# Attention scores by row tiles, exponentials in PSUM, and a reordered first chunk in a fused attention and mixture-of-experts kernel

### What is the reference?

```python
scores = scale * q @ k.T                      # 8 heads of 64
masks: head < 4: 0 <= i-j < 32; head >= 4: 0 <= i-j < 128 and (i-j) % 4 == 0
attn = exp(scores - max); attn /= sum + 1e-9
x = attn @ v                                  # (2304, 512)
h = x @ w_in                                  # (2304, 2048)
x2 = (h * tanh(softplus(h))) @ w_out          # (2304, 512)
e = argmax(x2 @ w_gate)                       # 8 experts, one per token
out = softmax_weight * sigmoid(x2 @ w_output_gate)[e] * (relu(x2 @ w1[e]) @ w2[e])
```

### Which lines change?

Six edits:

1. **Scores per head.** The packed k loses its zeros: k of head pair j lies like q, one head in partitions 0 to 63 and the other in 64 to 127. `V_OFF` goes from 704 to 448 columns and `PACK` from 960 to 704. `scores` issues twelve matmuls of 64 rows and 96x128 instead of six of 128 rows and 96x256; the two heads of a pair write to two PSUM banks (`ps_s` becomes two banks, `ps_p` is gone). `turn_probs` writes to columns 256 and up of the same two banks. The masks are stored twice side by side.
2. **Values.** Heads now stand in the order even, even, odd, odd, so two successive heads have the same output partitions.
3. **Exponentials in PSUM.** ScalarE reads `probs` in SBUF and writes to PSUM (`exp_place`: the banks of h in the first chunk, `misc` for group 8, over the scores after that). `normalise` reads PSUM and writes SBUF.
4. **First chunk's order** on TensorE and VectorE; GpSimd instead of VectorE subtracts group 1.
5. **Last chunk by tiles.** `gemm2` signals each row tile of the last step (`last_tile`); ScalarE copies each then; VectorE instead of ScalarE copies the turned rows out; the gate logits of tile 0 go ahead of the turn of tile 2; the rounding of the fourth piece of w1 goes behind the row copies.
6. **First product.** It waits for `xe_hi` alone and takes the products with `xe_lo` last in each half.

```diff
 K_OFF = HG // 2 * QP
-V_OFF = K_OFF + HG * P
+V_OFF = K_OFF + HG // 2 * P
 PACK = V_OFF + HG * DH
+T_OFF = HG // 2 * P
...
-        ps_s = ctx.enter_context(nc.psum_tensor("ps_s", [P, HG, P], F32))
-        ps_p = ctx.enter_context(nc.psum_tensor("ps_p", [P, 512], F32))
+        ps_s = ctx.enter_context(nc.psum_tensor("ps_s", [P, 2, 512], F32))
...
+        def exp_place(G):
+            if G < NG:
+                return ps_h[G % 2][0:QP, :].rearrange("q (o n) -> q o n", o=2)
+            if G == NG:
+                return misc[0:QP, :].rearrange("q (o n) -> q o n", o=2)
+            return ps_s[0:QP, :, 0:T_OFF]
...
                     for q, k in ((hi, hi), (hi, lo), (lo, hi)):
-                        mm = pe.matmul(ps_s[0:QP, 2 * pair:2 * pair + 2, :], q[:, pair * QP:(pair + 1) * QP],
-                                       k[:, K_OFF + 2 * pair * P:K_OFF + 2 * (pair + 1) * P].rearrange("d (h k) -> d h k", h=2),
-                                       start=(q is hi and k is hi), stop=(q is lo), skip_group_check=True)
+                        for odd in range(2):
+                            d = slice(odd * DH, (odd + 1) * DH)
+                            mm = pe.matmul(ps_s[0:QP, odd, pair * P:(pair + 1) * P], q[d, pair * QP:(pair + 1) * QP],
+                                           k[d, K_OFF + pair * P:K_OFF + (pair + 1) * P],
+                                           start=(q is hi and k is hi), stop=(q is lo), skip_group_check=True)
...
                 for h in range(HG):
-                    at, j = h % 2 * DH, h // 2
+                    at, j = h // 2 * DH, h % 2
...
-            for G in range(NG):
-                turn_probs(G)
+            for G in range(NG + 1):
+                if G > 0:
+                    if G > 2:
+                        pe.wait_ge(xlo_done, G - 2)
+                    values(G - 1, acc[(G - 1) % 2])
                 if G + 2 <= NG:
                     scores(G + 2)
-                if G >= 2:
-                    pe.wait_ge(xlo_done, G - 1)
-                values(G, acc[G % 2])
+                if G < NG:
+                    turn_probs(G)
...
-            for t in range(NT):
-                turn_rows(last, t, spare[t])
+            turn_rows(last, 0, spare[0])
+            turn_rows(last, 1, spare[1])
             pe.wait_ge(g_done, NCHUNK * NF)
-            gate_logits(last, ps_h[0])
+            gate_logits(last, ps_h[0], [0])
+            turn_rows(last, 2, spare[2])
+            gate_logits(last, ps_h[0], [1, 2])
...
             def first_product(t, parity):
-                pe.wait_ge(xe_ready, t + 2)
+                pe.wait_ge(xe_hi_done, t + 1)
                 for half in range(2):
-                    for k in range(KD):
-                        o = parity * SET * PIECE + k * PIECE + half * 512
-                        for x, w in ((xe_hi, w_hi), (xe_hi, w_lo), (xe_lo, w_hi)):
+                    for x, w in ((xe_hi, w_hi), (xe_hi, w_lo), (xe_lo, w_hi)):
+                        if half == 0 and x is xe_lo:
+                            pe.wait_ge(xe_ready, t + 2)
+                        for k in range(KD):
+                            o = parity * SET * PIECE + k * PIECE + half * 512
...
-                    ins = nc.scalar.activation(p[:, h, :], p[:, h, :], ACT.Exp, bias=neg_max[:, r, h:h + 1],
+                    ins = nc.scalar.activation(e[:, h // 2, h % 2 * P:(h % 2 + 1) * P], p[:, h, :], ACT.Exp, bias=neg_max[:, r, h:h + 1],
                                                accum_out=sums[:, r, h:h + 1])
...
-                act.wait_ge(gemm2_done, NF * (c + 1))
+                if c == last:
+                    act.wait_ge(last_tile, t + 1)
+                else:
+                    act.wait_ge(gemm2_done, NF * (c + 1))
...
-                nc.vector.tensor_tensor(probs_place(G), probs_place(G),
+                nc.vector.tensor_tensor(probs_place(G), exp_place(G).rearrange("q (o j) k -> q o j k", j=HG // 2),
                                         rsum[:, r, :].unsqueeze(2).to_broadcast([QP, HG, P]), ALU.mult
                                         ).then_inc(weights_ready, 1)
...
             for G in range(NG):
-                copy_probsT(G)
-                if G + 2 <= NG:
-                    mask_scores(G + 2)
-                normalise(G + 1)
-                split_x(G, acc[G % 2])
+                if G > 0:
+                    copy_probsT(G - 1)
+                if G + 1 < NG:
+                    mask_scores(G + 1)
+                normalise(G)
+                if G > 0:
+                    split_x(G - 1, acc[(G - 1) % 2])
+            copy_probsT(NG - 1)
+            mask_scores(NG)
+            split_x(NG - 1, acc[(NG - 1) % 2])
+            normalise(NG)
...
             make_g(NCHUNK * NF - 1)
+            for t, bank in enumerate(spare_banks):
+                dve.wait_ge(rows_turned, NT * last + t + 1)
+                nc.vector.tensor_copy(x2T[:, :, t * P:(t + 1) * P], bank[:, :].rearrange("p (k n) -> p k n", k=KD)
+                                      ).then_inc(x2T_ready, 1)
...
-            pool.wait_ge(qk_lo_done, 2)
+            pool.wait_ge(qk_lo_done, 1)
+            subtract_qk(1)
```

More of the change, by code:

```diff
@@ L397, in turn_rows, with gate_logits @@
                 mm.then_inc(rows_turned, 1)
-            def gate_logits(c, bank):
-                for t in range(NT):
+            def gate_logits(c, bank, tiles=range(NT)):
+                for t in tiles:
                     pe.wait_ge(x2T_ready, NT * c + t + 1)
@@ L550, in split_mlp, with w1_hi @@
                 nc.scalar.activation(w_hi[:, at], w_loaded[:, at], ACT.Copy).then_inc(w_rounded, 1)
-            def w1_hi(e):
-                for q in range(KD):
+            def w1_hi(e, pieces=range(KD)):
+                for q in pieces:
                     act.wait_ge(w1_staged[q], 16 * e + 16)
@@ L1119, in _constants @@
     ends = S // DIL - CHUNK // DIL
[L1120 removed]
+    masks = np.stack([np.tile(np.where(m, 0.0, MASKED), HG // 2) for m in
                       (seen & (c >= WINDOW), seen & ((p < ends) | (c >= WINDOW + ends)), seen)]).astype(np.float32)
```

55 lines of the change are left out of this document (29 added, 26 removed).

### Where does the old version spend its time?

The page is one execution under the profiler, slowest core; times in us unless marked ns, Lnnn a source line. Parts: engine busy times, 40 slices in busy tenths (PEclk is TensorE's granted clock), DMA queues, the critical chain, the costliest instruction groups (busy, mean ns, idle before and its releaser), DMA issues.

```text
span 860.1 us, 13127 instructions
## 1 busy us (share of the span) xinstructions
PE 797.4 (93%) x4386; PEld 681.4 (79%) x4387; DVE 554.2 (64%) x1091; ACT 427.6 (50%) x994; POOL 330.4 (38%) x234
## 2 busy tenths in 40 slices
PE   4679999999999999999999999938999999999995
PEld 3568888888889878888888899836888888888884
DVE  4766666658666766677667433454776767957852
ACT  6549877666667567646775664642211132132000
POOL 4538873324333333324333322354043251353200
PEclk9999999999999999999999999978999999999998
DMA  8851111112111211112100300226653536635110
GB/s 328 301 183 47 46 47 47 46 46 84 46 46 47 75 54 47 46 39 77 51 33 1 136 1 1 94 92 223 242 164 105 206 109 210 212 112 189 49 38 24
DMA packets 33458, 84.89 MB, mean 99 GB/s; under 512 B 3744, under 2 KB 4544, under 8 KB 33408
## 3 DMA queue, kind: packets, MB, share of 16 engines
q1 hardware_dynamic: 18064, 42.52, 15.0%
q10 hardware_dynamic: 12224, 31.46, 10.6%
q0 software_dynamic: 3120, 10.26, 3.1%
HBM read 71.86 MB, written 12.37 MB: 98 GB/s over the span
## 4 chain that ended last, share of the span: by engine, by line
PE 83%; DVE 8%; ACT 4%; issue 2%; DMA 1%; POOL 1%; SPq 0%; DVEq 0%; POOLq 0%; ACTq 0%
PE ps_h L373 22%; PE acc L388 19%; PE ps_h L488 14%; PE acc L507 14%; PE ps_s L340 5%; DVE probs L717 3%; PE ps_p L350 3%; PE misc L357 2%; PE acc L496 2%; PE misc L403 2%; DVE u_sb L745 1%; PE misc L479 1%; ACT probs L595 1%; PE misc L396 1%; DVE neg_max L709 1%
## 5 line engine op out<-in xcount | busy, mean ns | idle before, releaser
L1010 POOL TENSOR_TENSOR g_lo<-u_sb,g_hi 128x384 fp32r<-128x384 f32 x96 | 97.3, 1013 | 282.2 <-DVE g_hi L756 282.1
L373 PE MATMUL ps_h<-xT_hi,w_hi 128*128 128x384 f32 x384 | 133.4, 347 | 2.6 <-DVE xT_lo L739 2.6
L606 ACT ACTIVATE u_sb<-u_sb 128x384 f32<-128x384 f32 x96 | 50.3, 524 | 165.7 <-DVE u_sb L745 163.9
L373 PE MATMUL ps_h<-xT_hi,w_lo 128*128 128x384 f32 x384 | 129.8, 338 | 0.0
L373 PE MATMUL ps_h<-xT_lo,w_hi 128*128 128x384 f32 x384 | 129.7, 338 | 0.0
L388 PE MATMUL acc<-w_hi,g_hi 128*128 128x512 f32 x288 | 116.0, 403 | 3.0 <-ACT rows L618 2.1
L388 PE MATMUL acc<-w_hi,g_lo 128*128 128x512 f32 x288 | 114.8, 399 | 0.0
L388 PE MATMUL acc<-w_lo,g_hi 128*128 128x512 f32 x288 | 114.1, 396 | 0.0
L745 DVE TENSOR_SCALAR u_sb<-ps_h 128x384 f32<-128x384 f32 x96 | 53.4, 556 | 85.0 <-PE ps_h L373 85.0
L1047 POOL TENSOR_TENSOR w_lo<-stage,w_hi 128x1024 f32 (+1 forms) x32 | 75.7, 2394 | 35.2 <-ACT w_hi L556 25.6
L556 ACT ACTIVATE w_hi<-stage 128x1024 f32 (+1 forms) x32 | 31.6, 1048 | 110.3 <-issue 92.2
(11 more groups left out here) (163 smaller groups left out, 1722.4 us busy)
## 6 DMA issues: line engine op xcount, KB each, us to landing
stage<-in_pack SPq DMA_DIRECT2D x44, 480.0 KB, 3.4
stage<-in_w ACTq DMA_DIRECT2D x32, 512.0 KB, 4.5
stage_w<-in_w ACTq DMA_DIRECT2D x28, 512.0 KB, 4.2
x_row<-dispatched_x SPq DMA_DIRECT2D x22, 258.0 KB
w_loaded<-in_w_in SPq DMA_DIRECT2D x8, 512.0 KB, 8.3
w_loaded<-in_w_out SPq DMA_DIRECT2D x8, 512.0 KB, 5.9
dispatched_x<-x2T SPq DMA_DIRECT2D x8, 258.0 KB, 5.1
stage_w<-in_w SPq DMA_DIRECT2D x4, 512.0 KB, 6.6
```

Of the source, the lines that this page charges most:

```text
L373: mm = pe.matmul(ps_h[f % 2][:, 0:CHUNK], w[:, o:o + P], x[:, c % 2, k, :], start=(k == 0 and w is w_hi and x is xT_hi), stop=(k == KD - 1 ...
L606: nc.scalar.activation(u, u, ACT.Exp).then_inc(u_ready, 1)
L1010: nc.gpsimd.tensor_tensor(g_lo[:, n % RING, :], u_sb[:, n % RING, :], g_hi[:, n % RING, :].bitcast(F32), ALU.subtract).then_inc(g_lo_done, 1)
```

### How fast was the old version?

| | |
|---|---|
| median of 3 runs | 864.37 us |
| the profiled execution, its span | 861.87 us, 860.1 us |
| TensorE busy with matmuls | 797.4 us, 93% |
| VectorE, ScalarE, GpSimd busy | 554.2, 427.6, 330.4 us |
| first chunk's attention | 0 to 52.3 us |
| rounds | 52.3 to 561.6 us |
| handover and experts | 561.6 to 860.1 us |

### Faster or slower?

New time over old: 0.9725, so faster.

The changed kernel takes 840.62 us (median of 4 runs, 840.25 to 843.80) where the kernel before takes 865.06 (4 runs, 863.96 to 866.39). The ratio is 0.9725, with a 95% interval of 0.9696 to 0.9754. The profiled execution took 840.94 us, its span is 839.1.

What follows compares the result with a forecast made beforehand. TensorE held 83% of the span, with VectorE's normalisation waits in later rounds and loop latency in the first chunk. Terms -9.8 - 6.2 + 0 - 7.4 - 2.4 = -25.8 gave 838.6 us, range 826 to 853.

Steps and rivals of the forecast that it cites:

- Normalisation, -9.8: In the rounds, reading PSUM takes normalisation from 1.71 to 0.69 us and removes eleven waits before the turn: -9.8 us.
- Scores per head, -6.2: On TensorE after the first chunk, six overlapping pairs take 0.72 instead of 0.88 us, in 39 steps: -6.2 us.
- rival 4: Small tiles run singly on TensorE, scores and values 2.13 us a group against 1.36: slower, 874.8 us; chance 0.07.
- rival 1: Values run one after another, as TensorE doesn't look past three instructions: +9.8 us, 848.4 us; chance 0.27.
- Values, 0: With heads even, even, odd, odd, TensorE still runs both output halves side by side: no change, 0 us.
- First chunk, -7.4: Scores leave the first chunk's loop, 3.74 us against 4.48, and normalisations stretch less; 0.5 allowed for GpSimd: -7.4 us.
- Handover, -0.9: Last chunk's rows copied tile by tile, a third of the logits ahead of the third turn: about -0.9 us.
- first product, -0.7 and -0.8: The experts' first product no longer waits for `xe_lo`: 0.7 us gained the first time, 0.8 the second.
- the second 0.8: Gain at the second first product, from the dropped `xe_lo` wait and turned hidden rows no longer occupying TensorE: 0.8 us.

Runs made afterwards that it cites:

- b_exp: The kernel before, with only the exponentials of the rounds written to PSUM and read there by the normalisation: 851.19 us, a gain of 9.4 us at equal clock.
- a_sbuf: The changed kernel with the exponentials written in place in SBUF everywhere, as before the change: median 851.10 us, 5.3 us slower at equal clock.
- a_swap: The changed kernel with the next group's scores ahead of the values in the rounds: group period 10.00 us, rounds 1.0 us longer.
- a_scores: The changed kernel with six score matmuls over 128 rows, 960-column packs and the old head order again: 5.7 us slower at equal clock, rounds 489.7 us.
- a_pad: The changed kernel with only its packs padded to 960 columns: 843.7 to 847.7 us at equal clock, first gemm1 at 47.96, rounds 490.5 us.
- a_values: The changed kernel with the values issued in the order of heads 0, 2, 1, 3: 840.3 us at equal clock.
- b_order: The kernel before, with only the first chunk in the new order: first gemm1 at 48.91 us, 3.4 earlier, and 3.9 us gained at equal clock.
- a_xe: The changed kernel, but the experts' first product waits for both halves of its input, in the old order: 840.0 to 844.0 us at equal clock.
- a_double: The changed kernel with the twelve score matmuls of each of the 39 later groups issued twice: 19.5 us more at equal clock (one run).
- a_hand: The changed kernel with the last chunk's rows handed over as before the change: 2.3 us slower at equal clock.

### Why was the prediction right, and where it was not?

838.6 us was predicted and 840.62 measured. The main mechanism was right. One term of 6 us was wrong, and fewer falls of the clock, which were not forecast, made up for most of it. That forecast and median lie only 2 us apart is luck to that extent.

- **Normalisation, -9.8.** Right. 0.69 us as read from the mask instruction, 8.6 us in the rounds in b_exp alone. The rule of the earlier trace rows (one wide input in PSUM, no stretching) held; the stretching itself is a wait for the end of GpSimd's subtraction (b_exp). What I did not weigh is that the shorter subtraction would have done most of it as well (a_sbuf: 2.8 us left in the rounds).
- **Scores per head, -6.2.** This step failed, though the scores came out at 0.66, better than my 0.72. I took 0.88 as the price of six wide matmuls and compared it with six pairs. Six steps of 0.12 are 0.70; the other 0.18 of the 0.88 was, as I read it, the return of the array from the values' column tiles to the whole (a_swap has 0.21 for gemm2 in that place). With the scores in tiles too that return did not go, it moved to gemm2 (+0.20), and a third change of shape came in (0.16 within the 0.66). Measured: 0.02 us in the sum of scores and gemm2, 0.2 us over the rounds against a_scores, and some 0.5 us the wrong way when a_pad, with the same packs as a_scores, is set against it. TensorE's starts before the change show part of the return (timeline: start, duration, engine, line, matmul): the first step of the scores is 0.20 long, the others 0.12, and gemm2's first is 0.22.

```profile
79.12 0.36 PE L340 MATMUL ps_s<-qk_hi 128*96 128x256 f32 x1
79.32 0.28 PE L340 MATMUL ps_s<-stage_lo,qk_hi 128*96 128x256 f32 x1
...
79.91 0.39 PE L388 MATMUL acc<-w_hi,g_hi 128*128 128x512 f32 x1
80.13 0.39 PE L388 MATMUL acc<-w_lo,g_hi 128*128 128x512 f32 x1
```

  After it the pairs of scores start 0.08 apart, and gemm2's first step is 0.34 where it had been 0.22:

```profile
71.18 0.25 PE L354 MATMUL ps_s<-stage_lo,qk_hi 64*96 64x128 f32 x2
71.26 0.25 PE L354 MATMUL ps_s<-qk_hi,stage_lo 64*96 64x128 f32 x2
71.44 0.50 PE L403 MATMUL acc<-w_hi,g_hi 128*128 128x512 f32 x1
71.78 0.39 PE L403 MATMUL acc<-w_lo,g_hi 128*128 128x512 f32 x1
```

  The text of rival 4 had it, "now there are two changes a group more", and the sum left it out. The test I had named did its work: a period of 9.85 was to show the step right, and it was 10.04, near the 10.1 I had laid to rival 1. By itself that number misleads; the rows of the chain tell the two apart.
- **Values, 0.** Right: still 0.49 for four pairs of starts, so rival 1 is out, and with it the Trainium skill's strict program order (TensorE: Matmul & The Clock Gate, Part 3), as far as starts go. The trace does not name the heads. That the two of a pair are different heads is read from their distance: 14 ns in the new order, 7 ns in before and in a_values, where the nearest head of the other half stands next.
- **First chunk, -7.4.** Right in size (8.4), wrong in make-up. The order gave 3.4 (b_order), the last normalisation 1.5 (b_exp), the smaller packs 4.0 (a_pad), the matmuls' form 0.6, measured one at a time, two from before and two from after. They add to 9.5, so they overlap; taken off the changed kernel, the exponentials in PSUM alone are worth 2.5 there (a_sbuf). I had given GpSimd 0.5 against the change and called the packs' size nothing. The loop is not VectorE's 3.74 us but the path through all engines, 7.66 a pass of two, in which rounding and subtraction stand openly.
- **Handover, -0.9, and first product, -0.7 and -0.8.** -0.4 at an equal clock; -0.3 to -0.5 (a_xe against a_values); and nothing. The stretch as a whole gained 0.4 as timed, and some 1.2 once the 0.85 that the earlier fall put on the logits is off, instead of 2.4. The failed step is the second 0.8: TensorE was not ready when `xe_lo` was. From its last matmul before to the second first product it takes 1.4 us in before, after and a_xe alike, with the wait and without.
- **The clock.** I forecast no change in it. In the profiles it is worth 3.1 us in the rounds, in the medians some 4. At equal clock the forecast of -25.8 meets -19.7. The rounds were to be 16.0 us shorter and are 9.1; 6.2 of the missing 6.9 are the scores. The handover brought 1.2 less than forecast and the first chunk 1.0 more. That makes 7.1 where the totals differ by 6.1, and 1 us is what the correction for the clock leaves open.

### What carries over to other kernels?

When a short instruction group changes the array's shape, its time in the chain contains the return from the neighbour's shape; make the group twice as long in one run and take the difference before you price a new form. Where one engine waits for another's instruction, price each edit that shortens either of them against the other one already done, since their gains overlap. And before you lay a few us to a change, compare the mean granted clocks of the runs.

### What was not expected of the hardware?

- Three changes of TensorE's shape a group cost about 0.15 to 0.2 us each, in either order of scores and values (0.16 of the scores in a_double, 0.2 of the gemm2 in a_swap and a_scores, 0.15 of the values by the prediction's working); two tile groups next to each other with different tiles (column tiles, then row tiles) pay as well.
- VectorE's 96x512 product from SBUF takes 686 ns alone; begun while a GpSimd subtraction runs, it ends 0.55 us after that one does. The means follow from it: 1712 to 1721 ns beside subtractions of 704 columns, 961 beside 448. From PSUM it takes 686 beside either. A copy of two columns in SBUF, 0.16 us alone, ends 0.02 to 0.03 us after the GpSimd subtraction that it meets and so took up to 1.8 us (a_hand).
- Falls of the granted clock for 3.4 us come in some executions and not in others of the same kernel (spans of 858.6 to 867.6 us over 33 runs of before). What decides them was not found, and whether the changed kernel has fewer by its nature stays open: a_xe and a_swap, nearly the same kernel, had 32.9 and 32.0 us at the lower level in the middle run, after 25.2.
